# An attention and feed-forward kernel: its own tile for the second batch's k, and the attention step in another order

**Trace summary.** One profiled execution on the slowest core, in us unless ns is written; L12 is line 12 of the kernel. 1 busy time (PEld: TensorE's weight loads), 2 busy tenths in 40 slices (PEclk: granted clock), 3 DMA queues, 4 the chain that ended last, 5 costly groups with the idle time before them and its releaser, 6 DMA issues.

```text
span 1060.7 us, 14961 instructions
## 1 busy us (share of the span) xinstructions
PE 1011.5 (95%) x6050; PEld 810.1 (76%) x6050; DVE 610.6 (58%) x994; ACT 343.5 (32%) x551; POOL 252.7 (24%) x222
## 2 busy tenths in 40 slices
PE   6777888999999999999999999999999999999998
PEld 4554455778888888887888888888888888888887
DVE  2777788785576477756466644566366644563021
ACT  4654544333244244234322241223322241222111
POOL 0124554483994489250000000000000000000000
PEclk9999888999999999999999999999999999999999
DMA  8967742442653435133755525544445535542341
GB/s 254 364 200 262 267 177 83 147 153 106 240 200 140 161 140 210 71 119 109 269 211 195 209 99 198 208 174 163 161 169 187 208 115 183 208 149 80 119 159 40
DMA packets 47269, 183.17 MB, mean 173 GB/s; under 512 B 8160, under 2 KB 8160, under 8 KB 37600
## 3 DMA queue, kind: packets, MB, share of 16 engines
q1 hardware_dynamic: 40976, 147.21, 39.4%
q0 software_dynamic: 6224, 35.00, 8.7%
HBM read 134.62 MB, written 47.58 MB: 172 GB/s over the span
## 4 chain that ended last, share of the span: by engine, by line
PE 82%; DVE 11%; ACT 3%; issue 3%; DMA 1%; SPq 0%; ACTq 0%
PE ps L1093 27%; PE ps L726 25%; PE ps L1125 14%; PE ps L1116 5%; PE ps L994 2%; PE ps L740 2%; PE ps L876 2%; DVE h_lo L1485 1%; DVE spot L1785 1%; PE ps L785 1%; PE ps L814 1%; DVE sum L1563 1%; PE ps L833 1%; DVE weight_raw L1495 1%; DVE spot L1776 1%
## 5 line engine op out<-in xcount | busy, mean ns | idle before, releaser
L1093 PE MATMUL ps<-ys,slot 128*128 128x512 f32 x1512 | 345.8, 390 | 0.5
L1093 PEld LDWEIGHTS ps<-ys,slot 128*128 128x128 f32 x1512 | 283.2, 188 | 62.6 <-ACT spot L1168 3.9
L1776 DVE TENSOR_TENSOR spot<-ps,spot 128x512 f32<-128x512 f32 x108 | 74.2, 687 | 103.9 <-PE ps L1093 75.7
L1168 ACT ACTIVATE spot<-ps 128x512 f32<-128x512 f32 x90 | 52.8, 596 | 207.5 <-PE ps L1093 196.3
L726 PE MATMUL ps<-ln_hi,w_out_s_lo 128*128 128x512 f32 x280 | 109.0, 389 | 0.0
L726 PE MATMUL ps<-ln_lo,w_out_s_hi 128*128 128x512 f32 x280 | 108.9, 389 | 0.0
L726 PE MATMUL ps<-ln_hi,w_out_s_hi 128*128 128x512 f32 x280 | 108.9, 389 | 0.0
L1125 PE MATMUL ps<-w_out_s_lo,h_hi 128*128 128x512 f32 x216 | 84.0, 389 | 0.0
L1125 PE MATMUL ps<-w_out_s_hi,h_hi 128*128 128x512 f32 x216 | 84.0, 389 | 0.0
L1125 PE MATMUL ps<-w_out_s_hi,h_lo 128*128 128x512 f32 x216 | 84.0, 389 | 0.0
L1301 ACT ACTIVATE u<-ps,neg_max 128x1024 f32<-128x1024 f32 x36 | 40.2, 1118 | 124.2 <-DVE neg_max L1654 124.1
(11 more groups left out here) (151 smaller groups left out, 1482.6 us busy)
## 6 DMA issues: line engine op xcount, KB each, us to landing
slot<-w_operands SPq DMA_DIRECT2D x36, 1792.0 KB, 7.3
w_operands<-stage POOLq DMA_DIRECT2D x18, 1024.0 KB, 4.9
k_raw<-in_k_dram SPq DMA_DIRECT2D x32, 288.0 KB, 4.4
v_raw<-in_v_dram SPq DMA_DIRECT2D x8, 1152.0 KB, 6.2
q_raw<-in_q_dram SPq DMA_DIRECT2D x32, 288.0 KB, 4.4
y_features<-yst SPq DMA_DIRECT2D x9, 1024.0 KB, 4.5
y_raw<-y_features SPq DMA_DIRECT2D x9, 1024.0 KB, 5.4
out_dram<-spot SPq DMA_DIRECT2D x36, 256.0 KB, 2.0
```

Source lines behind the costliest of these rows:

```text
L1093: last = pe.matmul(ps[:, group_bank(g, k), :], w[:, a - 1, i, kk, :], ys[:, b, j, kk, :], start=n < 4 and kk == 0 and e == 0, stop=kk == K ...
L1168: return act.activation(dst, src, ACT.Copy)
L1776: dve.tensor_tensor(dst[:, :], a, b, op).then_inc(ready, 1)
```

**Starting point.**

| what | value |
|---|---|
| median of 3 runs | 1063.74 us |
| the profiled execution's own time | 1062.53 us |
| its span in the profile | 1060.7 us |
| TensorE (PE) busy | 1011.5 us, 95% |
| VectorE (DVE) busy | 610.6 us, 58% |
| ScalarE (ACT) busy | 343.5 us, 32% |
| GpSimd (POOL) busy | 252.7 us, 24% |
| mean granted TensorE clock | 0.985 of full speed |
| chain that ended last | PE 82%, DVE 11%, ACT 3%, issue 3%, DMA 1% |
| PE busy of the 15 us from 45 / 90 / 135 / 195 us | 10.77 / 11.33 / 11.61 / 15.00 us |
| granted clock of the same stretches | 1.00 / 0.98 / 0.77 / 1.00 |
| share of the DMA engines busy, 0 to 15, 15 to 30, 30 to 45 us | 0.82, 0.89, 1.04 |

**Reference program.**

```python
# q, k, v: (8 batches, 8 heads, 576, 64); p: (8, 8, 32, 64); float32
def sm_attn(qq, kk, vv):
    s = scale * np.matmul(qq, kk.transpose(0, 1, 3, 2))
    s = s - np.max(s, axis=-1, keepdims=True)
    a = np.exp(s)
    a = a / (np.sum(a, axis=-1, keepdims=True) + 1e-09)
    return np.matmul(a, vv)
p_packed = sm_attn(p, k, v)
x = sm_attn(q, p_packed, p_packed)        # -> 4608 tokens x 512
# first feed-forward: w_in 512x1024, w_out 1024x512
h = x @ w_in
e = np.exp(h - h_max)
solu = h * e / (np.sum(e, axis=-1, keepdims=True) + 1e-09)
x = (((solu - mu) / np.sqrt(var + 1e-06) * g_ln) @ w_out)
# second feed-forward: w1, w2, w3 512x768, w_out 768x512
out = np.maximum(np.maximum(x @ w1, x @ w2), x @ w3) @ w_out2
```

**Modification.** The second batch's k gets its own tile `k_raw_second`, with its own semaphores, and is loaded ahead of the first v; the first q is loaded ahead of the second p; the third batch's k goes into `k_raw`. In the step, ScalarE copies q pieces 0, 1, 2 and 3, and VectorE the piece QH, which ScalarE copied before; VectorE's list has the packed copy ahead of `inverse2(b, 1)`, `centre` at its end ahead of `max1`, and `lo_m` behind the `turn_out` calls. GpSimd splits w_out behind `scale2` and the stores. The first tile of block 0 (`up(0, 0)`) writes banks 2 and 3 and not 4 and 5: it waits for the second scores' transposes, `merge(B - 2)` stands at the place that it has in other steps and waits for no `h_used`, and `scores2(B - 1, g)` waits for `h_used` of that tile.

```diff
@@ -112,6 +112,7 @@
     w_out_base = cursor[0]
     w_out_s = place_split("w_out_s", [P, K1, DM])
     w_out_raw = place_at(w_out_base + K1 * DM * 4, "w_out_raw", [P, K1, DM])
+    k_raw_second = place_at(w_out_base, "k_raw_second", [P, QH, J, D])
     ln_base = cursor[0]
     ln = place_split("ln", [P, K1, BLK])
     w_out2_s = place_split("w_out2_s", [P, K2, DM])
@@ -221,6 +222,7 @@
     ident_zero, ident_ready, zeroed = sem("ident_zero"), sem("ident_ready"), sem("zeroed")
     w_in_loaded = sem("w_in_loaded")
     k_loaded = [sem(f"k_loaded{i}") for i in range(QH)]
+    k_second_loaded = [sem(f"k_second_loaded{i}") for i in range(QH)]
     v_loaded, q_loaded, p_loaded = sem("v_loaded"), sem("q_loaded"), sem("p_loaded")
     turn_copied = [sem(f"turn_copied{i}") for i in range(2)]
     kT_filled, pT_filled, qT_filled, packedT_filled = sem("kT_filled"), sem("pT_filled"), sem("qT_filled"), sem("packedT_filled")
@@ -330,6 +332,13 @@
 
     Q_ORDER = (QH, 0, 1, 2, 3)
 
+    def k_raw_of(b):
+        return k_raw_second if b == 1 else k_raw
+
+    def k_loaded_of(b):
+
+        return (k_second_loaded, 16) if b == 1 else (k_loaded, 16 * b if b else 16)
+
     def first_col(b):
         return 0 if b % 2 == 0 else TAIL
 
@@ -368,7 +377,7 @@
 
     def h_bank(t, i):
         if t == 0:
-            return (4, 0, 4, 6)[i]
+            return (2, 0, 4, 6)[i]
         return 2 * ((i + (t == 1)) % 2)
 
     def t_bank(t, i):
@@ -413,10 +422,12 @@
         def _(sp):
             def load_k(b):
                 for h in range(QH):
-                    if b > 0:
-                        sp.wait_ge(kT_filled, (QH + 1) * (b - 1) + (QH + 1 if b == 1 else h + 2))
-                    sp.dma_start(k_raw[:, h, :, :].rearrange("p j d -> p (j d)"), k_v[b][:, h, :])\
-                        .then_inc(k_loaded[h], 16)
+                    if b == 2:
+                        sp.wait_ge(kT_filled, QH + 1)
+                    elif b > 2:
+                        sp.wait_ge(kT_filled, (QH + 1) * (b - 1) + h + 2)
+                    sp.dma_start(k_raw_of(b)[:, h, :, :].rearrange("p j d -> p (j d)"), k_v[b][:, h, :])\
+                        .then_inc(k_loaded_of(b)[0][h], 16)
 
             def load_p(b):
 
@@ -449,10 +460,10 @@
 
             load_k(0)
             load_p(0)
+            load_k(1)
             load_v(0)
-            load_k(1)
+            load_q(0)
             load_p(1)
-            load_q(0)
             for b in range(0, B - 2):
                 load_k(b + 2)
                 load_p(b + 2)
@@ -667,15 +678,14 @@
             for b in range(B - 1):
                 for g in range(QUADS):
                     sub2(b, g)
-                if b > MEAN_STEP:
-                    hi_w_out(b - MEAN_STEP - 1)
                 for g in range(QUADS):
                     scale2(b, g)
-                if b > MEAN_STEP:
-                    lo_w_out(b - MEAN_STEP - 1)
                 if b >= 2:
                     store_weights(b)
                     store_merged(b)
+                if b > MEAN_STEP:
+                    hi_w_out(b - MEAN_STEP - 1)
+                    lo_w_out(b - MEAN_STEP - 1)
 
             def block_scale(t):
 
@@ -763,8 +773,9 @@
                 bank = take_bank("k", b, n)
                 x = k_order(b)[n]
                 for h in range(QH) if x == QH else (x,):
-                    pe.wait_ge(k_loaded[h], 16 * b + 16)
-                turn_rows(bank, k_raw, x).then_inc(kT_filled, 1)
+                    loaded, count = k_loaded_of(b)
+                    pe.wait_ge(loaded[h], count)
+                turn_rows(bank, k_raw_of(b), x).then_inc(kT_filled, 1)
 
             def turn_p(b):
                 bank = take_bank("p", b)
@@ -849,6 +860,9 @@
                 pe.wait_ge(*turn_done("q", b, QH - 1))
                 pe.wait_ge(*turn_done("q", b, QH))
                 wait(pe, s2_turned, QUADS * b + g)
+                if b == B - 1:
+
+                    pe.wait_ge(h_used, 1)
 
                 def small(jj, h):
                     return packedT[b % 2][jj * D:(jj + 1) * D, QH * g + h, :]
@@ -867,9 +881,6 @@
 
                     pe.wait_ge(packed_first, b + 2)
                     pe.wait_ge(packed_second, b + 2)
-                    if b == B - 2:
-
-                        pe.wait_ge(h_used, 1)
                 for n in range(2):
                     for h in range(QH):
                         for g in range(QUADS):
@@ -903,9 +914,7 @@
 
                     if i == 0:
 
-                        pe.wait_ge(a1T_first, 2 * B)
-                        pe.wait_ge(a1T_second, B)
-                        pe.wait_ge(m_copied[0], B - 2)
+                        pe.wait_ge(s2_turned, QUADS * (B - 1))
                     elif i == 1:
                         pe.wait_ge(*turn_done("q", B - 1, QH - 1))
                         pe.wait_ge(*turn_done("q", B - 1, QH))
@@ -953,7 +962,7 @@
                     turn_packed(b + 1)
                 if second:
                     turn_q(b + 1, 2)
-                if third and first:
+                if third:
                     merge(b)
                 if second:
                     turn_q(b + 1, 3)
@@ -964,8 +973,6 @@
                     column_sums()
                 if first:
                     scores1(b + 2, 1)
-                if third and not first:
-                    merge(b)
 
             pe.wait_ge(ident_ready, 1)
 
@@ -1263,23 +1270,22 @@
                     copy_q(b + 1, 0)
                 if third:
                     exp2(b, 1)
+                if second:
+                    copy_q(b + 1, 1)
+                    copy_q(b + 1, 2)
                 if third and not first:
                     exp_h(0, 0)
-                if third and first:
+                if third:
                     copy_m(b, 0)
                     copy_m(b, 1)
+                if second:
+                    copy_q(b + 1, 3)
                 if third and b < 2:
                     hi_a(b)
-                if second:
-                    copy_q(b + 1, 3)
-                    copy_q(b + 1, QH)
                 if b == MEAN_STEP:
                     copy_columns()
                 if first:
                     exp1(b + 2, 0)
-                if third and not first:
-                    copy_m(b, 0)
-                    copy_m(b, 1)
 
 
             act.wait_ge(zeroed, 2)
@@ -1602,31 +1608,29 @@
                 if third:
                     turn_in(b, 1)
                     max2(b, 1)
-                if third and MEAN_STEP < b <= MEAN_STEP + K1 // 2:
-                    centre(b - MEAN_STEP - 1)
                 if third:
                     inverse2(b, 0)
                 if second:
                     take_packed(b + 1)
                 if third and not first:
                     max_h(0, 0)
+                if second:
+                    copy_packedT(b + 1)
                 if third:
                     inverse2(b, 1)
-                if second:
-                    copy_q(b + 1, 1)
-                    copy_packedT(b + 1)
-                if second:
-                    copy_q(b + 1, 2)
-                if third:
                     turn_out(b, 0)
                 if third and not first:
                     solu(0, 0)
-                if direct:
-                    lo_m(b, 0)
                 if third:
                     turn_out(b, 1)
                 if direct:
+                    lo_m(b, 0)
+                if second:
+                    copy_q(b + 1, QH)
+                if direct:
                     lo_m(b, 1)
+                if third and MEAN_STEP < b <= MEAN_STEP + K1 // 2:
+                    centre(b - MEAN_STEP - 1)
                 if first:
                     max1(b + 2, 0)
                     max1(b + 2, 1)
```

**Estimate beforehand.** Only the first 190 us could gain, where PE waits for short copies queued behind softmax work. Terms 2.5 + 3.6 + 2.4 + 1.0 = 9.5 us, from 1063.7 to 1054.2 us; predicted 1054 us, range 1048 to 1060 us.

**Effect.** Change in run time: -1.1%.

| | before | after |
|---|---|---|
| median | 1064.31 us (4 runs; the front has the first 3) | 1051.57 us (1051.44 to 1052.93, 4 runs) |
| after / before | | 0.989, 95% interval 0.9877 to 0.9902 |
| the profiled execution, and its span | 1062.53 us, 1060.7 us | 1052.93 us, 1051.1 us |
| mean granted TensorE clock | 0.985 | 0.987 |

The change makes the kernel about 12 us faster. One of the four executions before took 3966.64 us; the ratio leaves it out.

A forecast was written before the change was run, and what follows sets the result against it.

The forecast's parts named there:

- three steps without centring: Early attention steps: ScalarE can start copying q piece 1 about 1.2 us earlier than VectorE did; 3.6 us saved in all.
- three steps with centring: Later attention steps: waits for packed values go, but most returns as a later exponential; 0.8 us each, 2.4 us saved.
- last steps: End of attention: the merge no longer waits 1.5 us for the first tile's product, last second scores do; 1 us net.
- Steps: Attention steps: earlier q piece 1 copies and moved centring save 3.6 us without centring and 2.4 us with it.
- Start: First loads: with its own tile the second k comes ahead of v, ending PE's 2.76 us wait; 2.5 us saved.
- Centring: Later steps: moving it ends 5.3 us of packed-value waits but delays the row maximum; part of 0.8 us saved per step.
- way to a slower kernel: Centring ahead of the maximum and GpSimd's w_out split delay four steps by 2.3 us each, start's gain lost: about 1066 us.
- First tile: End of attention: the merge stops waiting 1.5 us for this tile's product, the last second scores wait instead; 1 us net saved.

**Why the time came within the predicted range, and which terms were wrong.**

The prediction was 1054 us, 9.5 us faster; the kernel took 1051.6 us, about 12 us faster. The direction and the place (the first 190 us) were right. The prediction left TensorE's clock out, and the sum came near because what the clock gave and what it took nearly cancelled in the whole change. That was luck. The table sets the terms of the prediction beside the two profiled executions, in us; a step is counted from one packed product (a batch's softmax weights times v on PE) to the next:

| stretch | predicted | before | after | difference | of it PE idle | of it PE busy |
|---|---|---|---|---|---|---|
| start, to the second packed product | -2.5 | 34.8 | 31.5 | -3.3 | -3.1 | -0.2 |
| three steps without centring | -3.6 | 61.7 | 59.2 | -2.5 | -4.6 | +2.1 |
| three steps with centring | -2.4 | 58.2 | 53.6 | -4.6 | -1.1 | -3.5 |
| last steps, to the last transposes of the feed-forward's first block | -1.0 | 39.7 | 40.5 | +0.8 | +0.3 | +0.5 |

The prediction counted six of the seven steps; the seventh, also with centring, is in the last row. The work is the same in both kernels, so a change of the busy time is a change of how fast PE ran. The two last columns are not independent: where PE runs slowly, the engines that it waits for catch up.

**The main cause is the new split of the q copies, and a large part of its worth is TensorE's clock.** With only that part of the change (ScalarE copies q pieces 0 to 3 and VectorE the fifth) the kernel took 1049.7 us, 13.3 us less than before, which is more than the whole change brings. In the kernel before, ScalarE stood idle while PE waited seven times, 12.9 us in total, for a copy that stood behind VectorE's softmax work. With the copy on ScalarE the wait is at most 0.6 us. In the profiled execution of that kernel the span is 13.9 us shorter; 5.9 us of that is idle time of PE and 8.0 us is busy time (1011.5 to 1003.5 us).

**Steps: the term was mis-sized.** The prediction counted 1.2 us for each of three steps and 0.8 us for three more, 6 us, by the time by which the copy can start earlier. It counted nothing for the seventh step, which has the same wait. With k tile (the second k's own tile and the new order of the loads) and copies' split, but without the other two parts, the three steps without centring got 4.1 us shorter and the next three 7.7 us. The term fails above all because it took every operation behind the wait at its old duration. Behind the wait the 32 matmul records of the merge took 2.8 to 3.7 us in most steps; they take 1.95 us when the wait is short. Between the fourth and the eighth packed product the copies' split alone saved 9.1 us: 6.7 us of busy time, of which 5.9 us is four shorter merges, and 2.4 us of idle time. That the clock is the reason, and not the order of the copies, was shown by leaving all copies where they were and putting 12 useless matmuls into the wait in each of seven steps: the kernel did more work and took 1059.0 us, 4.5 us less than before, with the granted clock of 100 to 160 us at 1.00 and not at 0.91, 0.83 and 0.83, and with merges of 1.95 us. The granted clock has two levels, 1.2 and 2.4 GHz, and the values between are read here as shares of time. The Trainium skill (TensorE: Matmul & The Clock Gate, Part 1) says that the clock is throttled by default and that activity releases it; the traces agree, as the useless matmuls raised the granted clock.

In the whole change the three steps without centring show the other side: PE lost 4.6 us of idle time there, but got 2.1 us slower, with the granted clock at 0.83 from 40 to 80 us and not at 1.00 and 0.91. With k tile and copies alone the same steps took 57.7 us (47.4 us busy), though their operations are the same.

**Start: right.** The prediction gave 2.5 us for the second k's own tile. Alone it brought 2.7 us by the medians (1060.3 us) and 3.6 us on top of the copies' split (1049.7 to 1046.1 us). The DMA engines, busy for 0.82 to 1.04 of the first 45 us before, did not take it back.

**Centring: the sign was wrong.** The prediction counted its move as part of a gain of 0.8 us a step. It named the right counterforce, that centring would stand ahead of the row maximum and the split of w_out ahead of GpSimd's next subtraction, and priced it too low; its way to a slower kernel (1066 us) came true in kind, but the copies' split outweighed it. Alone the move was worth nothing (ratio 1.0006, 0.9995 to 1.0017). With the copies' split it cost 7.2 us, and in the whole change 4.3 us by the medians (3.5 us by the ratios): with centring and the split of w_out put back the kernel took 1047.3 us.

The wait that the move removes was hardly on the path. A kernel that removed the same three waits of 1.75 us, without putting anything ahead of the maximum, took 69.19 us for four steps against 69.10; two of its steps got 0.35 us shorter and the third, at a lower clock, 0.8 us longer. VectorE is busy for 17.7 of 20 us in these steps once the copies are split, so it probably sets their length; no run made its list shorter to show it. What the move costs at a clock of 1.00 can be read in the first step with centring. With centring put back the packed product of that step starts at 90.69 us and the next at 108.01; in the whole change it is 90.75 and 108.77 us. The merge comes 0.6 us sooner, and then PE waits 0.85 us longer for a k copy that stands behind the exponential, because the maximum was late (first centring put back, then the whole change):

```profile
104.20 1.14 PE L751 MATMUL ps<-ident,k_raw 128*128 128x128 f32 x8 [0.86 <-ACT kT L1176]
```

```profile
104.08 1.14 PE L750 MATMUL ps<-ident,k_raw 128*128 128x128 f32 x8 [1.71 <-ACT kT L1175]
```

The other new wait comes from GpSimd's split of w_out, which now runs while VectorE needs to close the sums of the first softmax. In the timeline of the whole change VectorE's operation on 128x2 numbers, which takes 0.17 us with centring put back, lasts 1.92 us, to the end of GpSimd's subtraction, and PE waits 0.8 us for the copy behind it:

```profile
104.79 2.36 POOL L647 TENSOR_TENSOR w_out_s_lo<-weight_raw,w_out_s_hi 128x1024 fp32r<-128x1024 f32 x1
...
105.25 1.92 DVE L1514 TENSOR_SCALAR sum_eps<-sum 128x2 f32<-128x2 f32 x1 [1.02 <-ACT a L1204]
...
108.77 2.20 PE L844 MATMUL ps<-v_raw,a1T 64*64 64x128 f32 x72 [0.81 <-DVE a1T L1521]
```

The next step has the same (1.89 us). The Trainium skill (SBUF — State Buffer, Who interferes with whom) says that VectorE and GpSimd share a pair of ports under an exclusive lock, and that a tensor_scalar of VectorE can want it; the rows agree. Centring itself took 2.31 us with GpSimd's subtraction beside it and 1.41 us without.

These waits make only 0.7 us in that step. Most of the cost is the clock again: between the two profiled executions, 1045.2 and 1051.1 us long, PE's busy time grew from 1005.0 to 1010.4 us, 5.4 of the 5.9 us. In the three steps with centring the granted clock was 1.00 with centring put back; in the whole change it was 1.00, 0.91 and 0.90. No run took the collision away alone, so which of the two waits brings the clock down stays open. Doing the last of the four splits behind the last batch's softmax work gained at most 0.75 us, so the last step's queue on GpSimd is not the main part of it in the whole change.

**First tile: too high.** The prediction gave 1 us. Alone it brought nothing (ratio 0.9996, 0.9980 to 1.0012), with the copies 0.5 us of loss, and with k tile and copies 1.2 us of loss by the medians (2.3 us by the ratios), all at the edge of what can be told apart. The merge no longer waits, but the last second scores do, 2.6 us. Its use is against the cost of centring: without it the last step waits 5.3 us for the copy of the last merged values, with it 1.7 us.

So the whole, about -12 us, is made of -17.5 us from k tile and copies, 1 to 2 us lost with the first tile, and some 4 us lost with centring. The best version is the change without its other two parts: 1046.1 us, ratio 0.9835 (0.9822 to 0.9849).

**What to carry to other kernels.**

Where PE has short waits and the granted clock is below 1.00, price the operations behind the wait at the other level too: removing a wait can save more than the wait. Test it by filling the wait with useless matmuls; if the kernel gets faster, it is the clock. To see what the clock costs between two kernels with the same matmuls, compare PE's busy time: here the same 6050 records took from 1003 to 1012 us. And a wait is worth its length only if nothing else holds up the same step: here removing a 1.75 us wait made a step 0.35 us shorter at best, while VectorE was busy for 88% of the time.

**What was not expected of the hardware.**

- More work made the kernel faster: 84 extra matmuls, 1059.0 us against 1063.5 us.
- Where the low level falls depends on small shifts. Three kernels with k tile and copies, which differ only in later steps, took 19.5, 20.3 and 20.6 us from the third packed product to the fourth; the granted clock of 60 to 70 us was 0.83 in the first and 0.66 and 0.67 in the others. The five executions of the first lay within 1.3 us over the whole span. A lead of 2.2 us, won in the first steps by an earlier place of the low part of m, was kept for three steps and was gone after one slow product (2.94 us) and one slow merge (3.34 us).
- A VectorE operation on two columns took 1.92 us beside a GpSimd subtraction, and 0.17 us elsewhere.
